# Reordered early attention tiles, an earlier start of the second network, and u spread by TensorE

### Which function is being tuned?

```python
for t in range(S):
    cur = einsum('bhd,bhe->bhde', u * k_t, v_t)
    y[t] = einsum('bhd,bhde->bhe', r_t, state + cur)
    state = w * state + einsum('bhd,bhe->bhde', k_t, v_t)
h = maximum(x @ w_in, 0);  x = (h * h) @ w_out
h = x @ w_in2
solu = h * softmax(h)
out = (solu - mean) / sqrt(var + 1e-6) * g_ln @ w_out2
```

### What was edited?

- Early tiles: `rows` are loaded by one DMA instead of three, in the original token order, so the masks use one triangle and the diagonal one identity; rk, rows and v are issued in a new order, and the loads of w go to ACT's queue. Loads of rk for tiles 4 and 5 wait for scores instead of for the attention.
- Banks of PSUM: each early tile's state update gets a bank of its own tile; tile 3's scores get banks 4 and 7; tile 4's scores get 7 and 6, and two waits of the first block (g_lo_done before scores_ahead, borrowed_free at f = 1) go.
- PE's early order: dummies stand in four places (26 at the start, then 3, 5 and 3), none behind outputs of tile 1.
- k_decay is copied in three pieces; POOL takes w1_lo(0) and half of the diagonal of tile 3 (ACT the other half).
- u: one row is loaded, laid over the partitions by a one-row matmul, and copied by ACT.
- Second network: hidden2 of tiles 0 and 1 stand at f = 10 and 13 of the last block, with their maximum, exponent, times_h and variance; tile 0 is also normalised and turned there, and its hi and lo are made right after the block. The weights w2 are prepared from f = 6 instead of 8.

```diff
-WARM, WARM_WAIT, WARM_LAST = 18, 4, 6
+WARM_FIRST = 6
+WARM, WARM_WAIT, WARM_FIRST_OUTPUT = 26, 3, 5
+BEGIN = (10, 13)
...
-            return ((5, 6), (0, 1), (2, 3), (5, 6))[j] if early(i) else (7, HB0 + j % 2)
+            return ((5, 6), (0, 1), (2, 3), (4, 7))[j] if early(i) else (7, 6) if isinstance(i, int) and i == J else (7, HB0 + j % 2)
...
-            return ps[:, 7, 0:PAIRS * D] if early(i) else ps[:, 5, 2 * C:2 * C + PAIRS * D]
+            return ps[:, (5, 6, 2, 4)[j], 0:PAIRS * D] if early(i) else ps[:, 5, 2 * C:2 * C + PAIRS * D]
...
-        W2_SLOT = 8
+        W2_SLOT = 6
...
+            load_rows(0, 0)
+            sp.wait_ge(init_dve, 3)
+            load_rk(0, 0)
+            load_rows(1, 1)
             sp.wait_ge(pool_ready, 1)
-            load_tile(1, 1)
+            load_rk(1, 1)
+            load_rows(2, 2)
             sp.wait_ge(pool_ready, 2)
-            load_tile(2, 2)
             load_v(0)
-            load_tile(3, 3)
+            load_rk(2, 2)
+            load_rows(3, 3)
+            load_rk(3, 3)
...
-            act.dma_start(u_all[:], u_row.partition_broadcast(P)).then_inc(ld_u, 16)
+            act.dma_start(u_all[0:1], u_row.partition_broadcast(1)).then_inc(ld_u, 16)
...
+            act.wait_ge(u_spread, 1)
+            nc.scalar.activation(u_all[:], ps[:, 3, 0:DM], ACT.Copy).then_inc(u_ready, 1)
...
             diagonal(0)
+            k_decays()
             diagonal(1)
+            diagonal(2)
             early_copy(0)
+            diagonal(3)
+            early_copy(1)
+            w1_hi(0)
             early_hi(0)
-            diagonal(2)
-            early_copy(1)
+            early_copy(2)
             early_hi(1)
-            w1_hi(0)
-            early_copy(2)
+            early_copy(3)
             early_hi(2)
+            early_hi(3)
             w1_hi(1)
...
+                    if not attention and f - 1 in BEGIN:
+                        t = BEGIN.index(f - 1)
+                        maximum(t, t)
+                        times_h(t, t)
+                    if not attention and f - 2 in BEGIN:
+                        t = BEGIN.index(f - 2)
+                        variance(t, t)
+                    if not attention and f - 3 == BEGIN[0]:
+                        parameters(0, 0)
+                        turn(0, 0)
...
+            sum_ruk(0, 0)
             scale(1)
-            sum_ruk(0, 0)
+            sum_ruk(1, 1)
+            mask(0, 0)
             scale(2)
-            mask(0, 0)
-            sum_ruk(1, 1)
+            sum_ruk(2, 2)
+            mask(1, 1)
...
             scale(3)
-            mask(1, 1)
-            sum_ruk(2, 2)
-            early_lo(0)
             sum_ruk(3, 3)
             mask(2, 2)
+            mask(3, 3)
+            early_lo(0)
             update_state(0, 0)
...
-                    if attention and weights and f == 1:
-                        pe.wait_ge(borrowed_free, 1)
...
-                        pe.wait_ge(g_lo_done, 2)
                         scores_ahead(J, 0)
...
-                    if not attention and f == FT1 - 3:
-                        hidden2(0, 0)
+                    if not attention and f in BEGIN:
+                        hidden2(BEGIN.index(f), BEGIN.index(f))
...
-            scores(0, 0)
-            filled(lambda j: scores(j, j), 1)
-            filled(lambda j: scores(j, j), 2)
-            filled(early_outputs, 0)
-            filled(early_transposes, 0)
-            filled(early_outputs, 1)
-            filled(early_transposes, 1)
-            update(0, 0).then_inc(att_done, 1)
-            filled(lambda j: scores(j, j), 3)
-            filled(early_outputs, 2)
-            update(1, 1).then_inc(att_done, 1)
-            filled(early_transposes, 2)
-            filled(early_outputs, 3)
-            update(2, 2).then_inc(att_done, 1)
-            early_transposes(3)
-            update(3, 3).then_inc(att_done, 1)
-            warm(4, WARM_LAST)
+            warm(2, WARM_WAIT)
+            scores(1, 1)
+            warm(2, WARM_FIRST_OUTPUT)
+            early_outputs(0)
+            scores(2, 2)
+            warm(6, WARM_WAIT)
+            early_outputs(1)
+            pe.wait_ge(k_decay_ready, 3)
+            scores(3, 3)
+            early_transposes(0)
+            update_early(0)
+            early_outputs(2)
+            early_outputs(3)
+            early_transposes(1)
+            update_early(1)
+            early_transposes(2)
+            update_early(2)
+            early_transposes(3)
+            update_early(3)
             block_of(0, True, True)
...
-            hidden2(1, 1)
             hidden2(2, 0)
             steps(pe, step)
```

More of the change, by code:

```diff
@@ L172, in k_dec_of @@
         def k_dec_of(i, j):
-            return early_k_dec[j - 1] if early(i) and j in (1, 2) else k_dec[:]
+            return early_k_dec[j - 1] if early(i) and j else k_dec[:]
         raw2 = rkT[:].rearrange("p a b n -> p a (b n)")
@@ L299, in _ @@
         def _(sp):
[L300 to L306, removed]
@@ L318, in _, with load_rows @@
[L318 to L322, removed]
+                                 rk[bass.ds(i, 1), half].rearrange("a d n -> (a d) n")).then_inc(
+                                     ld_rk[j if early(i) else j % 2], 16)
+            def load_rows(i, j):
+                mine = rkv_of(i, j)
+                rows = tok[bass.ds(i, 1)].rearrange("a p (w n) -> (a p) w n", n=DM)
+                if early(i):
+                    sp.dma_start(mine[:, 0:2], rows[:, 0:2]).then_inc(ld_rkv[j], 16)
+                    return
+                sp.dma_start(mine[:, :, 0:DM // 2], rows[:, :, 0:DM // 2]).then_inc(ld_rkv[j % 2], 16)
+                for half in range(2):
+                    sp.dma_start(mine[half * HALF:(half + 1) * HALF, :, DM // 2:],
+                                 rows[(1 - half) * HALF:(2 - half) * HALF, :, DM // 2:]).then_inc(ld_rkv[j % 2], 16)
@@ L332, in _ @@
                 load_w1(sp, n)
+            for j in range(2):
+                sp.wait_ge(scores_done, j + 1)
+                load_rk(J + j, j)
             sp.dma_start(gcol[:], g_ln).then_inc(ld_g, 16)
@@ L347, in load_next @@
             def load_next(a, j):
-                sp.wait_ge(att_done, j + 1 if isinstance(a, int) and a == 1 and j < 2 else a * J + j - 1)
-                load_tile(a * J + j, j)
+                sp.wait_ge(att_done, a * J + j - 1)
+                load_rk(a * J + j, j)
+                load_rows(a * J + j, j)
             def move_heads(a, j):
@@ L446, in diagonal @@
                 sums = ruk[:, j].rearrange("p (q a) -> p a q", a=2)
[L447 to L453, removed]
+                for half in range(1):
+                    nc.gpsimd.tensor_tensor(attn_of(j, j)[half], ident[:].unsqueeze(1).to_broadcast([P, PAIRS, C]),
+                                            sums[:, half].unsqueeze(2).to_broadcast([P, PAIRS, C]), ALU.mult).then_inc(
+                                                diag_ready, 1)
             def decayed(i, j):
                 if early(i) and j == 0:
-                    pool.wait_ge(k_decay_ready, 1)
+                    pool.wait_ge(k_decay_ready, 2)
                 elif not early(i):
@@ L460, in decayed @@
                 elif j == 3:
[L461 to L464, removed]
+                    pool.wait_ge(init_dve, SETUP + 1)
+                keys = rkv_of(i, j)[:, 1].rearrange("p (h d) -> p h d", d=D)
+                if not early(i):
+                    nc.gpsimd.tensor_tensor(k_dec_of(i, j)[:, :, 0:D], keys, k_decay[:, :, 0:D], ALU.mult).then_inc(
+                        k_dec_ready, 1)
+                    return
+                for some, table in ((slice(0, H // 2), k_decay[:, 0:H // 2]), (slice(H // 2, H), early_k_decay)):
+                    last = nc.gpsimd.tensor_tensor(k_dec_of(i, j)[:, some, 0:D], keys[:, some], table[:, :, 0:D], ALU.mult)
+                last.then_inc(k_dec_ready, 1)
             def prepare(i, j, last=False):
@@ L473, in prepare @@
                     decayed(i, j)
-            products(0, 0)
-            products(1, 1)
+            for j in range(J):
+                products(j, j)
             decayed(0, 0)
-            products(2, 2)
-            decayed(1, 1)
-            products(3, 3)
             pool.wait_ge(diag_ready, 2 * J - 2)
@@ L483, in _ @@
             diagonal(3)
-            decayed(2, 2)
-            decayed(3, 3)
+            decayed(1, 1)
+            pool.wait_ge(w1_hi_done, 1)
+            nc.gpsimd.tensor_tensor(win_lo[:, 0:W1C], raw(0), f32(win_hi[:, 0:W1C]), ALU.subtract).then_inc(w1_lo_done, 1)
+            for j in range(2, J):
+                decayed(j, j)
+            pool.wait_ge(early_y_done, J)
+            nc.gpsimd.memset(attn[:].rearrange("p (a q) n -> p a q n", a=2)[:, :, PAIRS // 2:], 0.0).then_inc(attn_zeroed, 1)
+            pool.wait_ge(rkT_scaled, J)
+            pool.wait_ge(k_decay_ready, 3)
             for j in range(J):
@@ L533, in _, with k_decays @@
```

(125 more changed lines are left out.)

136 lines of the change are left out of this document (69 added, 67 removed).

### Where does the old version spend its time?

One profiled execution on the slowest core, in us unless ns is written; L12 is line 12 of the kernel. 1 busy time (PEld: TensorE's weight loads), 2 busy tenths in 40 slices (PEclk: granted clock), 3 DMA queues, 4 the chain that ended last, 5 costly groups with the idle time before them and its releaser, 6 DMA issues.

```text
span 696.0 us, 12833 instructions
## 1 busy us (share of the span) xinstructions
PE 684.4 (98%) x4630; PEld 578.5 (83%) x4630; DVE 452.0 (65%) x720; ACT 277.9 (40%) x442; POOL 198.4 (29%) x157
## 2 busy tenths in 40 slices
PE   7989999999999999999999999999989999999998
PEld 5778888888888888888888888888879999999998
DVE  6587776455546667454535534357688888888873
ACT  2543444323242324222333234344355444555553
POOL 8753433034403342144202201000123233222220
PEclk9999999999999999999999999999999999999999
DMA  8735652043302232233303311021144444444441
GB/s 198 215 80 164 159 143 80 13 112 104 92 0 79 79 93 65 52 95 90 79 0 84 89 37 58 1 63 58 41 153 150 169 143 157 163 151 143 143 144 45
DMA packets 62226, 69.37 MB, mean 100 GB/s; under 512 B 5872, under 2 KB 54128, under 8 KB 62192
## 3 DMA queue, kind: packets, MB, share of 16 engines
q1 hardware_dynamic: 60320, 63.99, 31.7%
q10 hardware_dynamic: 1872, 4.92, 2.6%
HBM read 48.70 MB, written 20.19 MB: 99 GB/s over the span
## 4 chain that ended last, share of the span: by engine, by line
PE 92%; DVE 3%; ACT 1%; SPq 1%; POOL 1%; issue 1%; DMA 1%; POOLq 0%
PE ps L953 18%; PE ps L955 17%; PE ps L954 17%; PE ps L1095 13%; PE ps L1140 9%; PE ps L1146 5%; PE ps L1030 3%; PE ps L970 2%; PE ps L1035 2%; PE ps L944 2%; PE ps L948 2%; PE ps L945 2%; PE ps L995 1%; DMA x2T<-rk 1%; PE ps L960 1%
## 5 line engine op out<-in xcount | busy, mean ns | idle before, releaser
L808 DVE SCALAR_TENSOR_TENSOR ps<-ps,relus 128x512 f32<-128x512 f32 x96 | 67.1, 699 | 166.9 <-ACT relus L588 166.9
L588 ACT ACTIVATE relus<-ps 128x512 f32<-128x512 f32 x96 | 57.4, 598 | 259.3 <-PE ps L955 252.8
L953 PE MATMUL ps<-xT_hi,win_hi 128*128 128x512 f32 x270 | 105.2, 390 | 1.0 <-DVE attn L754 1.0
L954 PE MATMUL ps<-xT_lo,win_hi 128*128 128x512 f32 x270 | 105.1, 389 | 0.0
L955 PE MATMUL ps<-xT_hi,win_lo 128*128 128x512 f32 x270 | 105.1, 389 | 0.0
L953 PE MATMUL ps<-g_hi,wout_hi 128*128 128x512 f32 x252 | 100.5, 399 | 0.0
L955 PE MATMUL ps<-g_hi,wout_lo 128*128 128x512 f32 x252 | 98.3, 390 | 0.0
L954 PE MATMUL ps<-g_lo,wout_hi 128*128 128x512 f32 x252 | 98.2, 390 | 0.0
L1095 PE MATMUL ps<-win_hi,xs 128*128 128x512 f32 x288 | 81.5, 392 | 0.0
L469 POOL TENSOR_TENSOR rkT<-rkT,decay 112x1024 f32<-112x1024 f32 x20 | 53.8, 2690 | 94.8 <-DMA rkT<-rk 94.8
L499 POOL TENSOR_TENSOR xs<-x2T,xs 128x384 fp32r<-128x384 f32 x24 | 24.3, 1016 | 171.7 <-ACT xs L630 171.7
(11 more groups left out here) (162 smaller groups left out, 1178.9 us busy)
## 6 DMA issues: line engine op xcount, KB each, us to landing
ln_turned<-rkT SPq DMA_DIRECT2D x22, 512.0 KB, 2.7
rkT<-rk SPq DMA_DIRECT2D x44, 192.0 KB, 3.3
rkv<-tok SPq DMA_DIRECT2D x20, 288.0 KB, 3.9
rkv<-tok SPq DMA_DIRECT2D x40, 144.0 KB, 3.8
xT_hi<-ln_turned SPq DMA_DIRECT2D x44, 128.0 KB, 2.6
xT_lo<-ln_turned SPq DMA_DIRECT2D x44, 128.0 KB, 2.7
out<-rkv SPq DMA_DIRECT2D x24, 192.0 KB, 2.6
x_heads<-y_heads SPq DMA_DIRECT2D x40, 96.0 KB, 2.9
```

The costliest lines, as they stand in the source:

```text
L588: nc.scalar.activation(relu, ps[:, HB0 + f % 2], ACT.Relu).then_inc(relu_done, 1)
L808: nc.vector.scalar_tensor_tensor(out=square, in0=square, scalar=0.0, in1=relu, op0=ALU.max, op1=ALU.mult).then_inc(square_done, 1)
L953: nc.tensor.matmul(out_ap, w_hi, x_hi, start=first, stop=False)
L954: nc.tensor.matmul(out_ap, w_hi, x_lo, start=False, stop=False)
```

### What were the times without the change?

| what | value |
|---|---|
| median of three runs | 698.96 us |
| the profiled execution: its time, its span | 697.85 us, 696.0 us |
| TensorE matmul (PE) busy | 684.4 us, 98% of the span |
| VectorE (DVE), ScalarE (ACT), GpSimd (POOL) busy | 452.0, 277.9, 198.4 us |
| granted TensorE clock, 40 slices | digit 9 (90% or more) in every slice |
| dummies (line 960) in the chain that ended last, after 26 us | 1.12, 1.13, 1.12 and 0.93 us |
| first block of the first network starts on PE | 38.66 us |

### Faster or slower?

Change in run time: -1.7%.

| | before | after |
|---|---|---|
| median, 4 runs each on one chip | 698.78 us (698.33 to 699.45) | 686.45 us (685.82 to 689.41) |
| ratio after to before, 95% interval | | 0.9831 (0.9801 to 0.9861) |
| span of the profiled execution | 696.0 us | 684.1 us |

A forecast was written before the change was run, and what follows sets the result against it. TensorE at full granted clock bounds nearly everything after 48 us, so only dummies and waits can be won: 4.5 + 1.5 + 1.0 + 2.6 - 0.8 = 8.8 us, giving 690.2 us, between 686.0 and 695.5 us.

The forecast's parts named there:

- the two places: Where TensorE runs dummies or waits: the opening before the first block's products at 38.66 us, and the second network's takeover.
- Dummies in series: Opening: 5.7 us of dummies in series with early work go; DVE and ACT work comes to the front, so 4.5 us gained.
- Loads of the early tiles brought forward: Opening: one DMA per tile and an earlier first load bring rk forward; DVE bounds the rest, 1.5 us gained.
- the load of rk which the prediction saw on the chain: Opening: a load of rk landing at 18.33 us, through which the chain of waits passes before the four runs of dummies.
- The two waits in the first block: First block: dropped waits of 0.8 and 1.0 us; splits of weights still queue on DVE, so 1.0 us gained.
- The takeover: Second network: TensorE's 2.6 us wait for the first output product's input goes, tile 0 being normalised and turned earlier.
- The loss among the last block's squares: Last block: the extra maximum, exponent and times_h may delay a product there, 0.8 us lost.
- The u row off the path: Load of u: off the path either way, wide or as one row; no gain or loss counted.
- The clock as the way to the other side: Opening: fewer dummies, granted clock falls, first slice (8.2 us) takes twice as long, 704.6 us; slower by over 0.2%: 0.07.

### Why was the prediction right, and where it was not?

The forecast was 690.2 us, a gain of 8.8 us, between 686.0 and 695.5 us; measured were 686.45 us, close to the lower end. The direction and the two places were right. The sum was 3.5 us short by the medians (12.3 us) and 3.1 us by the spans (11.9 us), nearly all of it in two terms, the waits in the first block and the takeover by the second network. The main cause of the gain is a shorter opening in TensorE's own queue: the last attention outputs come 8.5 us earlier. When 22 dummies are put back at their old stages, the changed kernel takes 692.06 instead of 686.45 us (690.76 and 691.72 against 685.82 to 686.82 us in executions at the full clock). The takeover brings the other 3.5 us.

- **Dummies in series, 5.7 us, of which 4.5 were counted: right where they stood, less behind it.** With only those 22 dummies (four runs of four, and six in front of the block) dropped from the kernel before, the first block starts 5.45 us earlier (33.21 against 38.66), while VectorE gives part of that back at a wait in the block: 3.8 us are left at its third slice, and the kernel takes 694.84 us beside 697.66. The chain of the kernel before could have told it: the four runs of four are on it, 4.3 us, but the six dummies in front of the block are not, since it passes through VectorE's splits there.
- **Loads of the early tiles brought forward, 1.5 us: the size came out, but by luck as far as the runs show.** Dummies and loads were to bring 6.0 us at the block's start, and 6.4 came; with late dummies and the block's two waits dropped alone, the block starts 1.3 us later than in the changed kernel (33.59 against 32.29). But the load of rk which the prediction saw on the chain isn't what moved the block. It is issued 5.2 us earlier, no one waits for it any longer, and the scaling that reads it still starts 1.0 us later than before (19.32 against 18.36), because VectorE is later there: even the first scores start 2.2 us later (12.44 against 10.22), behind the load of w and VectorE's decay tables. The opening is shorter although it starts its work later. The prediction didn't count that fewer dummies also stand between those scores and the late stages, 11 instead of 24. No run changes these dummies, the loads or the order of the stages alone, so their shares stay open.
- **The two waits in the first block, 1.0 of 1.8 us: mis-sized.** From the block's start to its third slice the time falls from 9.3 us (47.92 less 38.66) to 7.3 us (39.55 less 32.29), so 2.0 us were gained. Put back into the changed kernel they cost 2.0 to 3.7 us in executions at full clock. The step that failed is that splits on VectorE would take their place: in the changed kernel the split of output weights takes 1.01 us there, and TensorE doesn't wait. In the kernel before with dummies and waits dropped the same split takes 3.10 us, 1.8 us of waits for VectorE do appear, and that kernel takes 691.96 us.
- **The takeover, 2.6 less 0.8 us: mis-sized, 3.5 us.** From the last attention outputs to the last copy the lead grows from 8.5 to 12.0 us. Besides the wait of 2.6 us that was counted, two waits of 0.4 us at weight loads went, which the list of the matmuls' waits doesn't carry. The loss among the last block's squares didn't occur: in the kernel after, no matmul of TensorE waits behind the first block's start. The takeover alone in the kernel before gives 694.97 us beside 697.66.
- **The u row off the path: right for u itself; what its load does beside it stays open.** With u loaded wide the changed kernel takes 691.61 us, 5.2 us more, although u itself is there in time. The load of w stands behind it in the same queue and lands 0.9 us later, and w heads the chain to the first scores; the prediction asked what waits for u, and not what shares its queue. But all four of these executions lost clock, and the one that lost least took 688.86 us, no more than the changed kernel's 689.41 us when that lost as much. No run separates the load's own price from the clock's.
- **The clock as the way to the other side: not taken, but close by.** The changed kernel's profiled execution holds the full granted clock, 1.00 in each stretch of 2 us from 8 to 50 us, with fewer dummies behind its first scores. Yet one of its four executions had a mean clock of 0.998 and took 689.41 us, some 3 us more than the other three, and with u loaded wide all four had 0.993 to 0.998. The 8.2 us at stake were overcounted: a slice of the block is 18 products (9 hidden, 9 output), so 36 are two slices. The opening now has little to spare.

The parts aren't additive. Dropping late dummies alone leads by 3.8 us at the last attention outputs (405.51 against 409.31), dummies and waits together by 4.8, the whole change by 8.5: each removal uncovers VectorE behind TensorE until the order is changed too.

### What carries over to other kernels?

Price dummies by whether TensorE would have waited without them: where the chain of waits runs through the dummies themselves, they cost their full length, but look at once at which engine stands next in line, since it takes back a part (here 1.6 of 5.45 us). When a wait is dropped, its price is that of the kernel after the other edits, not the one listed before: a 1.0 us wait was 3.1 us once the dummies had gone. Look for waits at weight loads as well as at matmuls (two of 0.4 us here). Before calling a load harmless, see what is issued behind it on its queue, and compare executions at the same granted clock before giving it a price.

### What did the runs show of the hardware?

- **VectorE and GpSimd held each other up by order of issue.** In the kernel before with late dummies and two waits dropped, VectorE's split of 128 by 768 elements took 3.10 us when it started 0.09 us behind GpSimd's product (37.95 against 37.86 us), and the product took 2.38 us. In the changed kernel the two orders are swapped, by the timelines of VectorE and GpSimd after:

```profile
36.65 1.01 DVE L785 TENSOR_TENSOR wout_lo<-x2T,wout_hi 128x768 fp32r<-128x768 f32 x1
```

```profile
36.80 3.12 POOL L492 TENSOR_TENSOR rkT<-rkT,decay 112x1024 f32<-112x1024 f32 x1
```

  VectorE starts first and takes 1.01 us, and GpSimd's product takes 3.12 us. The Trainium skill, "SBUF — State Buffer", section "Who interferes with whom", says that a VectorE instruction with two inputs in SBUF contends with a GpSimd instruction that reads SBUF, and that the order of issue decides who blocks; these rows agree. The lead is only 0.15 us: with u loaded wide a split of the same size started 0.8 us behind GpSimd's product and took 3.15 us. VectorE's copies of the decay tables are slower beside GpSimd too: 1.01 and 1.00 us on the chain after, beside GpSimd's first products, where the kernel before took 0.29 us each, when GpSimd wasn't multiplying yet:

```profile
7.24 0.29 DVE L713 COPY decay<-xT 128x256 f32<-128x256 f32 x1
```

- **The granted clock fell to its lower level (0.50 of full, 1.2 of 2.4 GHz) after idle times of TensorE that it survived in other executions.** In the changed kernel 2.2 us of idle time before the first scores cost no clock; with u loaded wide 2.9 us did, and with dummies put back 3.3 us did. In the kernel before with dummies dropped, 2.4 us of waiting for the first output product were followed by the lower level, while the kernel before kept 1.00 there behind 2.6 us:

```profile
504.00:506.00 2.00, 2.00 (x6) 2.00 (x7) 1.86 (x8) 0.00 (x0) 0.00 (x0) 0.50 0.45 178
```

  It also fell without idle time: with u loaded wide to 0.50 at 32 to 34 us, and with the two waits put back to 0.50 from 30 us on, in both with TensorE counted busy on the small products ahead of the first block; the changed kernel passed the same products at 1.00. The kernel before itself, run beside the experiments, took 697.3 to 697.8 us in executions with a mean clock of 1.000 and 698.3 to 699.5 us at 0.997 or 0.998; that these too lost it at the takeover is likely, but no trace of such an execution was taken. With the takeover's part alone all five executions had 1.000. The Trainium skill, "TensorE: Matmul & The Clock Gate", Part 1, calls the throttled level the default, which activity releases; the falls behind idle time fit that, and the falls on small products it doesn't explain.
- **A small load landed later behind a wide one on its queue.** w's 0.8 KB took 3.44, 3.66 and 3.62 us to land behind a load of one row in three executions, and 4.39 us in the one trace behind a load of 192 KB. With the loads of the kernel before, where the wide load stands on ScalarE's queue and w on SyncE's, it took 3.4 to 3.5 us in four traces, so the wide load in flight isn't enough. No run here shows how the queue orders them inside; the Trainium skill, "DMA: Bandwidth & Descriptors", section "Two DMAs through the same engine are not ordered", says that within one queue of one DMA engine descriptors start in order.
